# Where GpSimd's weight sums, the folds, batch 0's loads and the last transform additions stand in an attention stage

### What is the reference?

```python
kv = einsum('bhsd,bhse->bhde', k, v)          # 8 batches, 8 heads, 576 tokens, 64 features
out = einsum('bhsd,bhde->bhse', q, kv)
x = out / sqrt(mean(out**2, -1) + 1e-6) * g_norm      # heads side by side: 576 x 512
u = x + real(fft(fft(x, axis=1), axis=2))             # mixing block 1
un = layer_norm(u);  x = u + relu(un @ w_ch1) @ w_ch2
u = x + U, V mixing over tokens                       # mixing block 2
out = u + relu(u @ w2_ch1) @ w2_ch2
```

### What does the change do?

On GpSimd the unit of a batch is summed between the second and the third product with `g_norm` instead of around `add_transform`, and behind the last batch all three raw operands come before the additions. On VectorE the second fold is cut in two, with the first unfolding between the halves, and the last `fix_row` moves into the dense part. ScalarE issues the loads of batch 0's v and, in the last batch, takes its third root behind two copies. On SP the load of batch 1's q moves ahead of the constants, and the stores of the last two batches move.

```diff
 # SP
 load_kv(1)
+load_q(1)
 ... (five loads of constants)
-load_q(1)
 load_unit(UNITS[0])
...
+store_u(B - 2)
 store_unit(UNITS[6])
...
     if n == 1:
         store_unit(UNITS[7])
-        store_u(B - 2)
     load_w(n)
-store_u(B - 1)                      # now at step 2 of the dense part
 # SP -> ScalarE: batch 0's v
-    sp.dma_start(v0_sb[:, 0:4, cols], v_main[0][:, :, cols])...
-    sp.dma_start(v0_sb[0:64, 4, cols], v_rest[0][:, cols])...
+    act.dma_start(v0_sb[:, 0:4, cols], v_main[0][:, :, cols])...
+    act.dma_start(v0_sb[0:64, 4, cols], v_rest[0][:, cols])...
 # ScalarE, a batch
-root(b, 2)
 if more:
+    root(b, 2)
     copy_kv(b + 1)
-for t in range(NT):
-    copy_cos(b - 1, t, first)
+    copy_cos(b - 1, 0, first); copy_cos(b - 1, 1, first)
+else:
+    copy_cos(b - 1, 0, first); copy_cos(b - 1, 1, first)
+    root(b, 2)
+copy_cos(b - 1, 2, first)
 # VectorE, a batch
-fold(b, 1, False)
+fold_tokens(b, 1, False)
 unfold(b - 1, 0, first)
+fold_features(b, 1, False)
 unfold(b - 1, 1, first)
...
-fix_row(B - 1)                      # now at step 2 of the dense part
 # GpSimd
 for b in range(1, B):
-    for g in range(NT):
-        weigh(b, g)
-    if b == 1:
-        sum_unit(UNITS[0])
-    if b == B - 1:
-        sum_unit(UNITS[b])
+    weigh(b, 0)
+    weigh(b, 1)
+    sum_unit(UNITS[b if b > 1 else 0])
+    weigh(b, 2)
     for t in range(NT):
         add_transform(b - 1, t)
-    if b < B - 1:
-        sum_unit(UNITS[b])
+    if b == 1:
+        sum_unit(UNITS[1])
 raw(0, 0)
-add_transform(B - 1, 0)
-add_transform(B - 1, 1)
 raw(0, 2)
-add_transform(B - 1, 2)
 raw(0, 3)
+for t in range(NT):
+    add_transform(B - 1, t)
```

More of the change, by code:

```diff
@@ L424, in _ @@
                 sp.dma_start(k0_sb[:, 0:4, cols], k_main[0][:, :, cols]).then_inc(kv0_loaded[n], 16)
-                sp.dma_start(v0_sb[:, 0:4, cols], v_main[0][:, :, cols]).then_inc(kv0_loaded[n], 16)
                 sp.dma_start(k0_sb[0:64, 4, cols], k_rest[0][:, cols]).then_inc(kv0_loaded[n], 16)
-                sp.dma_start(v0_sb[0:64, 4, cols], v_rest[0][:, cols]).then_inc(kv0_loaded[n], 16)
             sp.dma_start(q0_sb[:, :, :], q_t[0]).then_inc(q0_loaded, 16)
@@ L595, in _ @@
                             store_out(g - 1, "22")
+                    if g == 0 and t == 2:
+                        store_u(B - 1)
                     if g < NG - 1:
@@ L999, in phase1_step @@
                 square(b, 2, False)
-                root(b, 2)
                 if more:
+                    root(b, 2)
                     copy_kv(b + 1)
-                for t in range(NT):
-                    copy_cos(b - 1, t, first)
+                    copy_cos(b - 1, 0, first)
+                    copy_cos(b - 1, 1, first)
+                else:
+                    copy_cos(b - 1, 0, first)
+                    copy_cos(b - 1, 1, first)
+                    root(b, 2)
+                copy_cos(b - 1, 2, first)
                 if first:
                     split_unit_hi(UNITS[0])
+            for n in range(2):
+                cols = slice(256 * n, 256 * (n + 1))
+                act.dma_start(v0_sb[:, 0:4, cols], v_main[0][:, :, cols]).then_inc(kv0_loaded[n], 16)
+                act.dma_start(v0_sb[0:64, 4, cols], v_rest[0][:, cols]).then_inc(kv0_loaded[n], 16)
             act.wait_ge(warm_zeroed, 1)
@@ L1220, in fold, with fold_tokens @@
             def fold(b, g, first):
+                fold_tokens(b, g, first)
+                fold_features(b, g, first)
+            def fold_tokens(b, g, first):
                 dve.wait_ge(x_ready, NT * b + g + 1)
@@ L1227, in fold, with fold_features @@
                                         ALU.subtract).then_inc(eo_ready, 1)
+            def fold_features(b, g, first):
                 dve.wait_ge(eo_ready, 2 * (NT * b + g + 1))
@@ L1464, in _ @@
                         lo_up(g + 1, 1)
+                    if g == 0 and t == 2:
+                        fix_row(B - 1)
                     if g == 0 and t == 36:
```

### What does the profiler show before the change?

The page is one execution under the profiler, slowest core; times in us unless marked ns, Lnnn a source line. Parts: engine busy times, 40 slices in busy tenths (PEclk is TensorE's granted clock), DMA queues, the critical chain, the costliest instruction groups (busy, mean ns, idle before and its releaser), DMA issues.

```text
span 1869.9 us, 25843 instructions
## 1 busy us (share of the span) xinstructions
PE 1758.9 (94%) x9908; PEld 1691.3 (90%) x9908; DVE 1376.1 (74%) x1559; ACT 783.4 (42%) x1126; POOL 601.4 (32%) x428
## 2 busy tenths in 40 slices
PE   5989878889999999999999999799999999999998
PEld 5777758879999999999999999789999999999998
DVE  4787875997786787777866768965856947758667
ACT  1333333634544544444444436334335434443442
POOL 2777873453042131240320213620410402303203
PEclk9989879989999999999999999899999999999999
DMA  7457548888788688787876678786766666766663
GB/s 250 160 200 233 189 163 295 304 325 308 254 293 287 247 286 286 264 301 256 296 261 239 241 252 308 284 306 221 240 240 240 233 240 248 248 222 238 229 248 121
DMA packets 123819, 470.04 MB, mean 251 GB/s; under 512 B 12273, under 2 KB 49649, under 8 KB 84018
## 3 DMA queue, kind: packets, MB, share of 16 engines
q1 hardware_dynamic: 123698, 468.39, 71.5%
HBM read 389.70 MB, written 78.64 MB: 250 GB/s over the span
## 4 chain that ended last, share of the span: by engine, by line
PE 71%; DVE 11%; POOL 8%; issue 5%; DMA 3%; SPq 1%; ACT 0%; DVEq 0%; POOLq 0%; ACTq 0%
PE pair L838 11%; PE pair L840 11%; PE pair L839 11%; PE pair L855 11%; PE pair L857 10%; PE pair L856 10%; DVE t_raw L1351 3%; DVE t_lo L1332 2%; PE tr_ps L722 2%; DMA in_sb<-x_dram 1%; POOL x_sb L1520 1%; POOL x_sb L1511 1%; DMA q_sb<-q_t 1%; POOL w_raw L1542 1%; POOL x_sb L1519 1%
## 5 line engine op out<-in xcount | busy, mean ns | idle before, releaser
L855 PE MATMUL pair<-t_hi,w_sb 128*128 128x384 f32 x1344 | 463.1, 345 | 32.1 <-DVE t_lo L1332 31.9
L838 PE MATMUL pair<-t_hi,w_sb 128*128 128x384 f32 x1344 | 460.8, 343 | 17.3 <-DVE h_sb L1369 9.2
L856 PE MATMUL pair<-t_lo,w_sb 128*128 128x384 f32 x1344 | 458.8, 341 | 0.0
L857 PE MATMUL pair<-t_hi,w_sb 128*128 128x384 f32 x1344 | 458.5, 341 | 0.0
L839 PE MATMUL pair<-t_lo,w_sb 128*128 128x384 f32 x1344 | 455.8, 339 | 0.0
L840 PE MATMUL pair<-t_hi,w_sb 128*128 128x384 f32 x1344 | 455.6, 339 | 0.0
L1332 DVE TENSOR_TENSOR t_lo<-t_raw,t_hi 128x768 fp32r<-128x768 f32 x300 | 349.0, 1171 | 17.1 <-ACT t_hi L1059 13.7
L1556 POOL TENSOR_TENSOR t_raw<-h_sb 128x768 f32<-128x768 f32 x60 | 150.3, 2504 | 574.1 <-PE pair L857 574.1
L1074 ACT ACTIVATE t_hi<-t_raw 128x768 fp32r<-128x768 f32 x240 | 202.1, 846 | 314.2 <-DVE t_raw L1351 236.1
L855 PEld LDWEIGHTS pair<-t_hi,w_sb 128*128 128x128 f32 x1344 | 255.0, 190 | 41.1 <-DVE t_lo L1332 40.8
L838 PEld LDWEIGHTS pair<-t_hi,w_sb 128*128 128x128 f32 x1344 | 252.8, 188 | 24.5 <-issue 19.7
(11 more groups left out here) (149 smaller groups left out, 2120.9 us busy)
## 6 DMA issues: line engine op xcount, KB each, us to landing
w_sb<-wc SPq DMA_DIRECT2D x260, 1024.0 KB, 4.9
wc<-w_sb SPq DMA_DIRECT2D x28, 1024.0 KB, 5.5
w_raw<-wr1a SPq DMA_DIRECT2D x24, 512.0 KB, 5.0
w_raw<-wr1b SPq DMA_DIRECT2D x24, 512.0 KB, 4.3
wc<-pb SPq DMA_DIRECT2D x16, 640.0 KB, 4.8
w_raw<-wr2a SPq DMA_DIRECT2D x10, 1024.0 KB, 7.0
wc<-pb_v SPq DMA_DIRECT2D x16, 640.0 KB, 4.8
w_raw<-wr2b SPq DMA_DIRECT2D x10, 1024.0 KB, 6.4
```

What stands on the lines that cost most here:

```text
L838: nc.tensor.matmul(ps, w_hi, hi[:, x, :], start=(fresh and x == 0), stop=False, skip_group_check=True)
L855: nc.tensor.matmul(ps, w_hi, hi[:, f, :], start=(fresh and k == 0 and f == 0), stop=False, skip_group_check=True)
L856: nc.tensor.matmul(ps, w_hi, lo[:, f, :], start=False, stop=False, skip_group_check=True)
L857: last = nc.tensor.matmul(ps, w_lo, hi[:, f, :], start=False, stop=(k == 3 and f == 1), skip_group_check=True)
```

### What were the times without the change?

| | before |
|---|---|
| time, median of 3 (us) | 1872.03 (1871.91 to 1872.23) |
| time of the profiled execution (us) | 1872.23 |
| its span in the profile (us) | 1869.9 |
| TensorE busy | 1758.9 us, 94% |
| VectorE busy | 1376.1 us, 74% |
| ScalarE busy | 783.4 us, 42% |
| GpSimd busy | 601.4 us, 32% |

### What happened to the run time?

Run time went down by 0.53%.

The changed kernel takes 1860.12 us (median of 4 runs, 1858.14 to 1865.05) against 1871.97 us (1871.77 to 1872.23): a ratio of 0.9947, with a 95% interval of 0.9926 to 0.9968. That is faster by about half a per cent: 11.85 us less, a little under half of the 25 us that were forecast. The profiled execution took 1865.05 us, its span is 1862.7 us, 7.2 us less than before's 1869.9.

What follows compares the result with a forecast made beforehand. No attention engine is full; GpSimd's order closes the 30.3 us batch loop. Savings of 11.5 + 5 + 3.5 + 5 = 25 us gave 1847 us, expected range 1835 to 1861 us.

Steps and rivals of the forecast that it cites:

- discount: Attention batches: of 3.4 us a batch only 2.3 us kept, for late normalising and sums slowing beside VectorE's fold.
- the 5 us of the tail: Behind the last batch: raw operands first remove most of TensorE's 8.2 us wait for ScalarE's copy; 5 us counted.
- the 5 us of the first and last batch: First and last attention batch: their sums also stood in front of the additions; moving them saves 5 us.
- start, to the first product of batch 1: Kernel start: q sent before the constants saves 2.6 us, loading v beside k about 1 us; 3.5 us.
- batches 2 to 6: Attention loop: GpSimd's sums move into its idle time, saving 2.3 us for each of five batches, 11.5 us.
- the strongest way to the other side: Attention: fold held throughout the sums, third product awaits a late unit; 3 us a batch more, about 1876 us; slower 0.04.
- the late unit: Attention: the third product also waits for a unit landing late; with the held fold, 3 us a batch more.
- the second queue as 1 us won: Kernel start: loading batch 0's v beside k takes off about 1 us more.

### Why was the prediction right on the side and wrong on the size?

The main cause of the outcome: the sums left the loop of a batch, as forecast, but they were put beside VectorE's first fold, which they slow or stop, so that 0.9 to 3.4 us of the 3.4 us a batch came back as a later third product. With the sums alone moved, the kernel took 0.9957 of before; with everything but the sums changed, 0.9963; with the whole change, 0.9947 on one chip and 0.9913 on another. With the whole change and the sums made to wait for the end of the fold, it took 0.9858 (0.9829 to 0.9887), an interval that meets neither of the two. The traces say the same without the start and the tail: from the first product of batch 1 to that of batch 7 it is 184.6 us before, 177.8 us with the sums alone moved, 183.3 us with all but the sums, 176.7 and 174.2 us with the whole change, and 165.3 us with the sums made to wait.

The step of the forecast that failed first is its discount: it kept 2.3 of 3.4 us a batch, and measured were 1.2 us in one trace and 1.7 us in the other. Beside it, the 5 us of the tail and the 5 us of the first and last batch failed, as told below. That 1860.12 us still lies inside the expected 1835 to 1861 us, by 0.9 us, is owed to the width of the range.

How the forecast terms came out, in us saved between the same marks of the profiled executions, each against the one trace of before (1869.9 us span). The second trace of the change is from another chip, so its column shows how far a term can move, too; the last column is the kernel whose sums wait for the fold:

| term | forecast | first trace, 1862.7 | second trace, 1851.4 | sums wait, 1842.8 |
|---|---|---|---|---|
| start, to the first product of batch 1 | 3.5 | 2.4 | 7.6 | 7.2 |
| batch 1 | part of 5 | 1.8 | 1.8 | 2.9 |
| batches 2 to 6 | 11.5 | 6.0 | 8.6 | 16.4 |
| batch 7, to the first dense product | part of 5 | -1.5 | -1.9 | 0.8 |
| dense part | 5 | -1.6 | 2.4 | -0.2 |
| sum | 25 | 7.2 | 18.5 | 27.1 |

- "Up to 3.4 us a batch come off the loop, I keep 2.3": the mechanism was right, the size was not. The first trace saves 0.1, 2.6, 0.7, 2.0 and 0.7 us in batches 2 to 6. The batch's length follows the distance from the first product to the third: 15.2 us from the third product to the end of the additions, where the next first product now begins (15.3 us before, with the sums still to come), plus 12.6 us where the engines take turns, 14.5 us where one fold instruction is held through the sums (4.09 us for a copy that takes 0.16 us undisturbed), 15.1 us in batch 2; before, that distance was 11.7 us. The forecast saw a fold instruction held for 3.25 us in the profile before, and put a small loss on it; a longer run of GpSimd instructions behind it holds it longer. Its other reason for the discount, that VectorE's normalising ends only shortly before the sums began, did not count: in both traces of the change GpSimd begins the first product of batches 2 to 7 at most 0.2 us after the end of its previous instruction. What was named as the strongest way to the other side, the fold held for the whole of the sums, is what happened, in four of the seven batches of the first trace and two of the second; the late unit that was to go with it did not, since the sums began right behind the second product.
- The Trainium skill, "SBUF — State Buffer", section "Who interferes with whom", says that VectorE instructions with two SBUF inputs contend with GpSimd instructions that read SBUF, by an exclusive lock, and that a reduction doesn't contend. The traces agree: the fold's sums of two SBUF operands are held (4.24 us in batch 6 of the first trace), the reduction takes 1.21 us beside the sums. The copy that was held for 4.09 us has one input, so the sentence doesn't cover it. And the hold outlasted a single instruction of GpSimd: a fold instruction was held through five sums and, in batch 2, through the four instructions of the second product and five sums, 6.66 us.
- Batches 1 and 7, 5 us: batch 1 gave 1.8 us, and batch 7 lost 1.5 us. The step that failed is that the sums of batch 7 "stood in front of the additions", and so in front of the end. In the trace before, VectorE is busy with its own fold and unfolding until 261.23, the very time at which the addition that it needs next ends, so little could be won by taking the sums away. In the first trace the third product came 2.8 us later, which is more than the loss. But batch 7 lost 1.9 us in the second trace, where the third product came only 0.9 us later, and 1.9 us with all but the sums changed, where it came no later, so that delay is not all of it; the rest stays open.
- The start, 3.5 us: right that q was the wait, and it is gone. How far the time then moves, 2.4 or 7.6 us, depends in the main on when v lands: with its second half late, at 17.4 us, TensorE stood 4.0 us, and the first product of batch 1 began at 51.3 us; with it in time, that product began at 46.2, 46.5 and 48.8 us in three traces. With v on the first queue again and q still ahead it began at 47.6 us, so no gain of the second queue is shown. With all loads as before it began at 53.7 and 51.8 us in two traces, so part of the difference is no matter of v. That the second trace's sum comes near the forecast is luck: its start won 4 us more than was counted. The forecast counted the second queue as 1 us won without looking at how two queues share what moves the data. The Trainium skill, "DMA: Bandwidth & Descriptors", section "Issuing engines are not separate DMA queues", says that starting transfers from several engines saves only the time of starting them; the traces agree, as the last of v was issued by 4.1 us instead of 6.3 and could still land at 17.4.
- The tail, 5 us: the forecast held that with the raw operands first TensorE's wait of 8.2 us for ScalarE's copy would mostly go. The cause it named did go: the third raw operand is ready 5.3 us after the first dense product instead of 13.2 us. But that operand, and the loads of weights, need the stored units, and the change put those stores behind the rows of batch 6. In the first trace 3.8 us went to a load and 3.2 us to ScalarE, 7.0 in all, and ScalarE's copy now stood behind another late load of a weight, not behind the raw operand. With that one store put back, the loads began 2.2 us ahead of the first dense product and the 3.8 us were gone; the wait for ScalarE was not, as it still stood 7.1 us for its weight. The dense part took 1587.2 to 1592.3 us in the five traces with the change's stores, 1587.9 and 1589.7 us in the two with before's tail, and 1585.7 us in the one with the store put back. So nothing of the 5 us is seen; what that store is worth in the whole time stays open, since the intervals overlap.
- The cutting of the second fold and the new place of ScalarE's third root: no term was put on them, and with the sums back where they were a batch took 30.1 instead of 30.3 us, so they are worth 0.3 us a batch at most.

The spread also went unforecast. The changed kernel's runs lie 7 us apart on the first chip, where before's lie 0.5 us apart. Two things were seen to vary between traces, the batches in which the fold is held and the landing of v. These two are not all of it: with all but the sums changed the runs lay 10 us apart, and so did those of the kernel before on the same chip.

### What carries over to other kernels?

An idle gap of GpSimd is not free room when VectorE works on SBUF operands in it: look at what VectorE does in the gap, and put GpSimd's work beside reductions and instructions that read PSUM (here a reduction took 1.21 us and an unfolding from PSUM 0.41 us beside GpSimd as without it). Here the move into the gap won 1.2 to 1.7 us a batch, and with a wait that kept the sums off the fold 3.3 us. When a stage is made to end earlier, follow the stores and loads that its end depends on as well: what isn't moved along with it, or is queued behind something later, becomes the next wait. And a term counted as won per batch needs the price of the new neighbour, not just that of the old place.

### What did the runs show of the hardware that had not been expected?

- Beside the same GpSimd instructions in the same order, a VectorE instruction of the fold was in some batches served in turn (0.7 to 0.9 us) and in others held until GpSimd's run of instructions ended (4.1 to 6.7 us). The one batch held longest in all five traces of that order, batch 2, is the one whose first product follows directly on other sums. Where every first product from batch 2 on follows directly on sums, as in the kernel before, the fold's first instruction is held in every such batch, for 3.25 us. That this decides it was not tried.
- With batch 0's k and v on two queues, the second half of v landed late in two traces of five, holding TensorE for 4.0 and 4.8 us, and without any wait of TensorE in the other three.
